# Attention: row-sum reciprocals spread by a DRAM round trip in place of TensorE transposes

## What was changed

The reciprocals [128 partitions x 6] are stored to a DRAM buffer as six rows of 128, element by element, and read back with two DMAs, one for each head, each of which gives its three rows to 64 partitions. Both are issued by ScalarE: the store in step 1, the load at the end of step 3, after a wait for the store. TensorE's function `reciprocals` and the two ScalarE copies go. The value matmuls wait for the normalisation of two chunks before in place of the copy of the reciprocals, and VectorE's normalisation waits for both loads.

```diff
--- before.py
+++ after.py
@@ -107,7 +107,8 @@
     row_sum = sb("row_sum", [P, 2, 3, 2])
     sum_eps = sb("sum_eps", [P, 6])
     inv_sum = sb("inv_sum", [P, 6])
-    inv_wide = sb("inv_wide", [P, 3, 2, D])
+
+    inv_rows = nc.dram_tensor("inv_rows", (2, 6, P), F32, kind="Internal").ap()
     inv_sb = sb("inv_sb", [P, HS])
     o_norm = sb("o_norm", [P, S])
 
@@ -138,9 +139,8 @@
     out_ready = sem("out_ready")
     eps_added = sem("eps_added")
     inv_ready = sem("inv_ready")
-    inv_spread = sem("inv_spread")
-    recips_ready = sem("recips_ready")
-    recips_moved = sem("recips_moved")
+    inv_out = sem("inv_out")
+    inv_in = sem("inv_in")
     normed = sem("normed")
     x_hi_ready = sem("x_hi_ready")
     x_lo_ready = sem("x_lo_ready")
@@ -361,9 +361,9 @@
                 pe.wait_ge(left_moved, CS * c + CS)
                 pe.wait_ge(right_moved, CS * c + CS)
                 pe.wait_ge(v_loaded[pair % 2], 32 * (pair // 2 + 1))
-                if c >= 1:
-
-                    pe.wait_ge(recips_moved, c)
+                if c >= 2:
+
+                    pe.wait_ge(normed, c - 1)
             for kt in (2 * part, 2 * part + 1):
                 for side in range(2):
                     last = pe.matmul(out_ps[c % 2][D * side:D * side + D, 0:HS],
@@ -371,16 +371,6 @@
                                      start=(kt == 0), stop=(kt == QT - 1))
             if part == 2:
                 last.then_inc(out_ready if c < CHUNKS - 1 else shared.values_done, 1)
-
-        def reciprocals(c):
-            pe.wait_ge(inv_spread, c + 1)
-            if c >= 1:
-
-                pe.wait_ge(normed, c)
-            for t in range(3):
-                rows = inv_wide[:, t, :, :].rearrange("p j d -> p (j d)")
-                last = pe.transpose(out_ps[(c + 1) % 2][:, t * P:(t + 1) * P], rows, ident[:, :])
-            last.then_inc(recips_ready, 1)
 
         def step(n):
             pair, s = divmod(n, PS)
@@ -390,8 +380,6 @@
             if w >= 1 and i in (1, 3, 5):
                 values(w - 1, i // 2)
             turn(n)
-            if w >= 1 and i == 3:
-                reciprocals(w - 1)
             if s == 6 and pair + 1 < PAIRS:
                 bits(pair + 1, 0)
             if s == 7 and pair + 1 < PAIRS:
@@ -423,7 +411,6 @@
         values(CHUNKS - 1, 0)
         values(CHUNKS - 1, 1)
         values(CHUNKS - 1, 2)
-        reciprocals(CHUNKS - 1)
         pe.wait_ge(shared.slice_lo, 2)
         hidden_tile(pe, shared, shared.hid[1], 1, 0)
         pe.wait_ge(shared.slice_lo, 3)
@@ -476,12 +463,12 @@
         def invert(c):
             dve.wait_ge(eps_added, c + 1)
             if c >= 1:
-                dve.wait_ge(inv_spread, c)
+                dve.wait_ge(inv_out, 16 * c)
             dve.reciprocal(inv_sum[:, :], sum_eps[:, :]).then_inc(inv_ready, 1)
 
         def normalise(c):
             cols = slice((c % 2) * HS, (c % 2 + 1) * HS)
-            dve.wait_ge(recips_moved, c + 1)
+            dve.wait_ge(inv_in, 32 * (c + 1))
             if c < CHUNKS - 1:
                 dve.wait_ge(out_ready, c + 1)
             else:
@@ -570,18 +557,22 @@
             act.activation(sum_eps[:, :], row_sum[:, c % 2, :, :].rearrange("p t j -> p (t j)"), ACT.Identity,
                            bias=eps_col[:, 0:1]).then_inc(eps_added, 1)
 
-        def spread(c):
+        def store_recips(c):
             act.wait_ge(inv_ready, c + 1)
-            if c >= 1:
-                act.wait_ge(recips_ready, c)
-            act.activation(inv_wide[:, :, :, :].rearrange("p t j d -> p (t j) d"),
-                           inv_sum[:, :].unsqueeze(2).to_broadcast([P, 6, D]), ACT.Copy).then_inc(inv_spread, 1)
-
-        def move_recips(c):
-            act.wait_ge(recips_ready, c + 1)
+            if c >= 2:
+                act.wait_ge(normed, c - 1)
+            act.dma_start(inv_rows[c % 2].rearrange("r q -> q r"), inv_sum[:, :],
+                          allow_slow_non_contiguous=True).then_inc(inv_out, 16)
+
+        def load_recips(c):
+            act.wait_ge(inv_out, 16 * (c + 1))
             if c >= 1:
                 act.wait_ge(normed, c)
-            act.activation(inv_sb[:, :], out_ps[(c + 1) % 2][:, 0:HS], ACT.Copy).then_inc(recips_moved, 1)
+            for j in range(2):
+                rows = inv_rows[c % 2].rearrange("(t j) q -> j t q", j=2)[j]
+                act.dma_start(inv_sb[j * D:j * D + D, :].rearrange("p (t q) -> p t q", t=3),
+                              rows.unsqueeze(0).to_broadcast([D, 3, P]))\
+                   .then_inc(inv_in, 16)
 
         def x_high(pair):
             act.wait_ge(normed, 2 * pair + 2)
@@ -594,11 +585,11 @@
                 add_eps(w - 1)
             move_left(n)
             if w >= 1 and i == 1:
-                spread(w - 1)
+                store_recips(w - 1)
             if n + 2 < STEPS:
                 exponentials(n + 2)
-            if w >= 1 and i == 4:
-                move_recips(w - 1)
+            if w >= 1 and i == 3:
+                load_recips(w - 1)
             if w >= 3 and w % 2 == 1 and i == 1:
                 x_high((w - 3) // 2)
             if s == 7 and pair + 1 < PAIRS:
@@ -629,9 +620,9 @@
             step(n)
         act.preload_act_table_set("mish")
         add_eps(CHUNKS - 1)
-        spread(CHUNKS - 1)
+        store_recips(CHUNKS - 1)
         meanwhile()
-        move_recips(CHUNKS - 1)
+        load_recips(CHUNKS - 1)
         for half in range(2):
             cols = slice(half * HS, (half + 1) * HS)
             act.wait_ge(normed, CHUNKS - 1 + half)
```

## What the kernel has to compute

```python
# attention: B=2, H=8, S=768, D=64, float32; 16 heads in all
mask = q_bucket[:, :, :, None] == k_bucket[:, :, None, :]   # 6 hash bits per row
scores = np.where(mask, scale * q @ k^T, -1e9)
attn = np.exp(scores - max(scores))
attn = attn / (np.sum(attn, axis=-1, keepdims=True) + 1e-09)   # the reciprocals of the change
out = attn @ v
# then a mish layer and an 8-expert layer on the (1536, 512) result
```

## The kernel as it stood

| what | value |
|---|---|
| median of 3 runs | 1509.22 us (1508.66 to 1509.46) |
| profiled execution: time / span | 1509.15 us / 1507.2 us |
| granted TensorE clock, mean | 0.999 |
| TensorE busy | 1498.6 us (99%) |
| ScalarE busy | 556.9 us (37%) |
| VectorE busy | 704.8 us (47%) |
| 100 to 150 us: TensorE / ScalarE / VectorE busy | 49.77 / 36.48 / 36.29 us |
| 150 to 200 us: TensorE / ScalarE / VectorE busy | 49.88 / 37.70 / 35.06 us |
| first normalisation and `reciprocals` shown in the timeline | VectorE L491 at 157.14 us; TensorE L382 at 150.60 and 163.84 us |
| ScalarE copy back (L584) in attention, median | 469 ns |
| the two DMA issues on ScalarE's queue at the start | 0.38 and 0.45 us |

### One profiled run, no edit

One profiled execution on the slowest core, in us unless ns is written; L12 is line 12 of the kernel. 1 busy time (PEld: TensorE's weight loads), 2 busy tenths in 40 slices (PEclk: granted clock), 3 DMA queues, 4 the chain that ended last, 5 costly groups with the idle time before them and its releaser, 6 DMA issues.

```text
span 1507.2 us, 19793 instructions
## 1 busy us (share of the span) xinstructions
PE 1498.6 (99%) x7714; PEld 1295.3 (86%) x7714; DVE 704.8 (47%) x1248; ACT 556.9 (37%) x1034; POOL 561.5 (37%) x420
## 2 busy tenths in 40 slices
PE   8999999999999999999999999999999999999999
PEld 7777777888888888999889988999889998899888
DVE  7767763111122466654444544444444444444444
ACT  7777776444453422234223232231222312223221
POOL 5644653444443533315133152331522415324040
PEclk9999999999999999999999999999999999999999
DMA  5443323222221201011010110100101101011011
GB/s 178 130 132 95 108 86 126 99 97 97 94 95 37 73 1 57 3 54 56 1 56 11 46 57 0 57 27 30 56 1 56 43 14 57 1 57 51 7 39 60
DMA packets 38173, 88.32 MB, mean 59 GB/s; under 512 B 4736, under 2 KB 6912, under 8 KB 38080
## 3 DMA queue, kind: packets, MB, share of 16 engines
q1 hardware_dynamic: 37792, 86.92, 18.3%
q10 hardware_dynamic: 288, 0.13, 0.0%
HBM read 74.26 MB, written 3.15 MB: 51 GB/s over the span
## 4 chain that ended last, share of the span: by engine, by line
PE 99%; DVE 1%; DMA 0%; ACT 0%; issue 0%; SPq 0%; ACTq 0%
PE ps L1070 12%; PE ps L1069 12%; PE ps L1068 12%; PE wide_ps L1000 10%; PE wide_ps L1002 10%; PE wide_ps L1001 10%; PE ps L354 5%; PE ps L369 5%; PE wide_ps L655 3%; PE ps L708 3%; PE wide_ps L656 3%; PE ps L709 3%; PE wide_ps L654 3%; PE ps L707 3%; PE wide_ps L310 2%; PE wide_ps L311 2%
## 5 line engine op out<-in xcount | busy, mean ns | idle before, releaser
L1070 PE MATMUL ps<-w_lo,ge_hi 128*128 128x512 f32 x768 | 300.2, 391 | 0.0
L1069 PE MATMUL ps<-w_hi,ge_lo 128*128 128x512 f32 x768 | 299.9, 391 | 0.0
L1068 PE MATMUL ps<-w_hi,ge_hi 128*128 128x512 f32 x768 | 299.4, 390 | 0.0
L947 POOL TENSOR_TENSOR w_lo<-stage_a,w_hi 128x512 fp32r<-128x512 f32 x64 | 63.7, 1016 | 513.6 <-ACT w_hi L1163 513.6
L1343 DVE SCALAR_TENSOR_TENSOR out_sb<-ps,route,out_sb 128x512 f32<-128x512 f32 x168 | 126.1, 751 | 228.4 <-PE ps L1070 228.4
L1199 ACT ACTIVATE ge_hi<-c 128x384 fp32r<-128x384 f32 x192 | 96.9, 525 | 296.3 <-DVE c L1305 167.2
L1070 PEld LDWEIGHTS ps<-w_lo,ge_hi 128*128 128x128 f32 x768 | 144.1, 188 | 30.3
L1069 PEld LDWEIGHTS ps<-w_hi,ge_lo 128*128 128x128 f32 x768 | 144.1, 188 | 28.7
L1068 PEld LDWEIGHTS ps<-w_hi,ge_hi 128*128 128x128 f32 x768 | 144.2, 188 | 28.3
L1000 PE MATMUL wide_ps<-xa_hi,w_hi 128*128 128x384 f32 x448 | 150.5, 336 | 0.1
L1002 PE MATMUL wide_ps<-xa_hi,w_lo 128*128 128x384 f32 x448 | 150.1, 335 | 0.0
(11 more groups left out here) (176 smaller groups left out, 2967.8 us busy)
## 6 DMA issues: line engine op xcount, KB each, us to landing
staged<-slices SPq DMA_DIRECT2D x44, 512.0 KB, 3.6
stage_a<-slices SPq DMA_DIRECT2D x32, 512.0 KB, 5.4
stage_b<-slices SPq DMA_DIRECT2D x64, 256.0 KB, 2.8
k_raw<-k_t SPq DMA_DIRECT2D x15, 384.0 KB, 4.7
q_raw<-q_t SPq DMA_DIRECT2D x13, 384.0 KB, 3.4
v_sb<-v_p SPq DMA_DIRECT2D x16, 192.0 KB, 2.5
out<-out_sb SPq DMA_DIRECT2D x12, 256.0 KB, 2.0
q_mask<-q_st SPq DMA_DIRECT2D x14, 192.0 KB, 3.6
```

Of the source, the lines that this page charges most:

```text
L1068: pe.matmul(bank, ge_hi[:, f, rows], w2_hi[:, f, :], start=(f == 0), stop=False)
L1069: pe.matmul(bank, ge_lo[:, f, rows], w2_hi[:, f, :], start=False, stop=False)
L1070: last = pe.matmul(bank, ge_hi[:, f, rows], w2_lo[:, f, :], start=False, stop=(f == 3))
```

## On the chip

New time over old: 1.0415, so slower.

The change made the kernel slower: 1571.17 us median of 5 runs (1566.99 to 1576.41) against 1509.22 us, a ratio of 1.0415 (95% interval 1.0402 to 1.0429), or 62 us. The profiled execution took 1567.79 us, its span is 1566.0 us, 58.8 us above that of before.

The account below looks back on a forecast made before the run. The prediction took TensorE as the limit until attention ends near 245 us. From 1509.2 us it took off 5.1 for the transposes and added 0.6 for the end of attention: 1504.7 us, between 1501 and 1520.

Parts of the forecast that it names:

- Taking the 48 transposes off TensorE: Attention on TensorE: a step shortens from 0.96 to 0.64 us, 0.32 us for each of 16 chunks, 5.1 us in all.
- +0.6 for the end of attention: End of attention: store and load stand in series, giving back 0 to 1 us, entered in the sum as +0.6.
- Three DMA issues on ScalarE fit into its idle time: ScalarE in attention: issues 1.35 us against 1.0 for two dropped operations; about 0.4 us more per chunk fits its idle quarter.
- A load of 3 to 4 us fits before the normalisation: Between load and normalisation at the next chunk: about as much as 5.2 us is free, so the load fits.
- The store lands in 4.5 to 6 us: Store of 768 4-byte pieces: 4.5 to 6 us estimated, against 5.2 us before ScalarE reaches the load.
- The strongest way to the other side: Store takes 8 us or more, TensorE waits 1.5 us per chunk: +24, 1528 us; slower by over 0.2% had chance 0.32.

## Looking back

### Why the prediction was wrong

The prediction said 1504.7 us, between 1501 and 1520; the kernel took 1571.17 us, 62 us more than before.

The main cause is the store of the reciprocals, which writes 768 pieces of 4 bytes side by side into DRAM. It lands after 8.4 us (median) in place of the 4.5 to 6 of the forecast, and the key mask's transfer, issued behind it on the other queue, landed only after it. With the same 768 pieces put 512 bytes apart the store landed in 2.5 us and the kernel took 1510.26 us; with the 3 KB in 128 pieces of 24 bytes it landed in 1.8 us, and the kernel took 1504.72 us. (Both show times only: the first read an input in place of the reciprocals, the second read them in another order.)

Step by step:

- Taking the 48 transposes off TensorE is worth 5.1 us: right. From the turn of the probabilities to the next scores the step takes 0.63 us after the change, 0.96 before. The kernel with the 24-byte store, which has all the rest of the change, was 4.5 us faster than before, which is the forecast sum: -5.1, and +0.6 for the end of attention.
- Three DMA issues on ScalarE fit into its idle time: right, though they took 0.37 us for the store and about 0.63 for each load, 1.6 us in place of the 1.35 forecast. With the 24-byte store TensorE waited 0.8 us for ScalarE in the whole of attention.
- A load of 3 to 4 us fits before the normalisation: right with a fast store. With the 24-byte one the loads landed in 3.3 us (median), and VectorE waited 9.8 us for them in all, none of which reached TensorE; in the changed kernel they took 4.6 us.
- The store lands in 4.5 to 6 us, about when ScalarE, 5.2 us later, issues the load: this is the step that failed; it landed after 8.4 us. I scaled it from the nearest row, 3 KB in 128 pieces in 3.0 us, which was a load from DRAM into SBUF. The count of the pieces alone does not set the flight: side by side, 128, 384 and 768 pieces (of 24, 8 and 4 bytes) took 1.8, 4.4 and 8.4 us, some 10 ns for each piece more, an estimate from these medians; 512 bytes apart, 768 took 2.5 us. The Trainium skill, in the Specifications of "DMA: Bandwidth & Descriptors", says that below 512 bytes the DMA engine does a read-modify-write. By that rule all 4-byte pieces would cost alike; the two flights of 8.4 and 2.5 us show that where the pieces lie must be added to it. That neighbours wait for each other's read-modify-write would fit, but no run here shows it.
- The strongest way to the other side was named rightly (the scattered store takes 8 us or more, and ScalarE, held at the load, stops TensorE), but sized at 24 us, 1528 us in all, and left outside the range. TensorE's waits for ScalarE came to 24.7 us; that they match is in part luck, since they were 12 waits of up to 5.9 us and not 1.5 us in each of 16 chunks. Three costs came on top. TensorE waited 13.1 us for the key mask, a 192 KB transfer on SyncE's queue that the scores need, which stood in no sum. At the end of attention, where store and load stand in series and the forecast gave 0 to 1 us, it waited 5.4 us. And its clock was lower behind the stalls: 0.94 from 20 to 296 us and 0.79 from there to 312, worth 20 us at most.
- That other transfers would be held up was not thought of. It is a cost of its own: the store put beside the unchanged kernel, with nothing reading it, made that kernel 27.3 us slower (1536.54 us), and TensorE waited 18.1 us for the key mask. As far as the packet records tell, what is held up is the landing and not the packets: in one chunk of the changed kernel the records of store and key mask end by 102.5 us and the DMA engines stood idle to 104.5, but the two landed at 105.70 and 105.88 us, and all seven key-mask transfers landed 0.2 us behind the store issued before them. The Trainium skill, in Queues, rings and completion order of the same page, says that a DMA engine takes turns between the queues that have work. The trace does not contradict taking turns for the packets, but that did not keep a key-mask transfer beside the store from taking 7.64 us to land in place of 2.5.
- Moving the waits did not help. When the loads read an input and no longer waited for the store, one in mid-attention landed 12.45 us after its issue and one at the end 18.98 us, VectorE waited 53.5 us for them in all, and the kernel took 1574.99 us; with the loads two steps later it took 1582.81 us, and TensorE's waits for the key mask rose to 25.5 us. While the slow store stayed, its delay came out at whichever engine was next.

What stays open: how close two pieces may lie before they hold each other up (4-byte pieces were tried with no gap and at 512 bytes; those of 8 and 24 bytes with no gap alone); whether it is the gap or the stretch of DRAM, 3 KB against 384 KB, that counts; and what happens in the 7 us or so between the last packet record of the store and its landing.

### What to carry to other kernels

A small store with a transposed pattern, one element per piece, side by side in DRAM, can be dear out of all proportion to its bytes: here 3 KB took 8.4 us, and the 192 KB transfer issued behind it on the other queue landed no sooner. Where it can be arranged, let each partition write its few elements as one piece (1.8 us here), or put the pieces apart (2.5 us), and look at the landing times of the other queue's transfers as well as at those of the new one. What it then costs to read the rows back in their right order, no run here shows: there is no kernel here that is both right and faster. When a stall goes away at one engine and the time does not, look for it at the next engine that needs the same transfer before moving waits about.

### What the runs showed of the hardware that was not expected

- 768 pieces of 4 bytes: 8.4 us side by side, 2.5 us at 512 bytes apart, from the same place in SBUF and on the same queue.
- The cost does not show as busy time of the queue: its packets took 1.2% of 16 engines' span in the changed kernel and 1.4% with the spread store, which was 61 us faster. In both kernels the packets of a store can pass within 0.5 us; the store issued at 149.21 us, side by side, landed 7.7 us after the last of these packets, the one issued at 144.17 us, apart, 1.0 us after.
- A 192 KB transfer from SBUF to SBUF on SyncE's queue, issued 2.3 to 3.6 us behind the 4-byte store on ScalarE's, landed 0.2 us behind it in all seven cases of the changed kernel; in the one shown its packets were over by 102.5 us, 3.4 us before it landed.
- A stall of TensorE cost twice: behind the one of 3.17 us six transposes took 1.48 us at the lower clock (0.50 from 161.70 to 165.10 us), and 0.82 us at the higher.
